# Linear attention with two routed feed-forward layers: block table on GpSimd, one-step rounding, the last logits' scatter put first, the first router's first group turned earlier

**Profiler page.** How to read it: one execution, slowest core, us unless ns; L and a number is a source line. 1 busy time by engine, 2 the same in 40 slices (tenths; PEclk the granted TensorE clock), 3 DMA queues, 4 the chain that set the end, 5 groups by cost and what they waited for, 6 DMA issues and landing times.

```text
span 738.3 us, 13722 instructions
## 1 busy us (share of the span) xinstructions
PE 676.1 (92%) x4974; PEld 481.1 (65%) x4974; DVE 256.2 (35%) x755; ACT 262.0 (35%) x713; POOL 144.7 (20%) x140
## 2 busy tenths in 40 slices
PE   6999999999999847999933999999999999999993
PEld 3666666676666634666622777677667767776771
DVE  4666766766675681333326000010001001000100
ACT  4776666667665273333330111111111111111110
POOL 4112222131221002333320111111111111111111
PEclk9999999999999977999965899999999999999998
DMA  6446476466521704999976010101576010101000
GB/s 131 109 142 176 113 213 158 126 165 167 138 69 41 259 7 132 392 386 382 377 243 221 29 43 28 43 18 39 201 283 255 11 43 21 37 28 37 32 25 14
DMA packets 108974, 98.44 MB, mean 133 GB/s; under 512 B 76616, under 2 KB 81752, under 8 KB 108928
## 3 DMA queue, kind: packets, MB, share of 16 engines
q1 hardware_dynamic: 97088, 86.89, 36.8%
q0 software_dynamic: 5200, 10.58, 4.6%
q10 hardware_dynamic: 6640, 0.34, 0.6%
HBM read 89.82 MB, written 12.62 MB: 139 GB/s over the span
## 4 chain that ended last, share of the span: by engine, by line
PE 86%; DMA 5%; DVE 3%; issue 2%; ACT 1%; POOLq 0%; POOL 0%; ACTq 0%; DVEq 0%
PE out_ps L1423 20%; PE pS L1410 16%; PE out_ps L1248 8%; PE ring L1221 6%; PE pS L1187 6%; PE ring L1410 5%; PE out_ps L1454 4%; PE pS L1434 4%; PE pS L1207 3%; PE ring L1259 2%; PE ring L1371 2%; PE ring L1168 2%; DMA x_mid<-gate_pairs 1%; PE ring L1269 1%; ACT pT L695 1%
## 5 line engine op out<-in xcount | busy, mean ns | idle before, releaser
L1423 PE MATMUL out_ps<-w,probs 128*128 128x512 f32 x272 | 119.5, 592 | 0.0
L805 ACT ACTIVATE probs<-pS 128x256 f32<-128x256 f32 x66 | 25.4, 385 | 235.0 <-PE pS L1410 235.0
L1410 PEld LDWEIGHTS pS<-probs,w 128*128 128x128 f32 x816 | 95.5, 195 | 8.7 <-issue 7.6
L1410 PE MATMUL pS<-probs,w 128*128 128x128 f32 x816 | 95.7, 277 | 0.7 <-ACT probs L771 0.7
L1423 PEld LDWEIGHTS out_ps<-w,probs 128*128 128x128 f32 x272 | 50.4, 190 | 56.9 <-issue 56.9
L695 ACT COPY pT<-ring 128x384 f32<-128x384 f32 (+2 forms) x128 | 58.1, 493 | 71.1 <-PE ring L1221 70.3
L1143 DVE TENSOR_SCALAR pT<-out_ps,this_gate 128x512 f32<-128x512 f32 x22 | 16.5, 750 | 189.7 <-PE out_ps L1423 189.7
L719 ACT ACTIVATE probs<-pS,nmax 128x128 f32<-128x128 f32 (+3 forms) x128 | 66.2, 533 | 3.8 <-DVE nmax L921 2.7
L921 DVE TENSOR_REDUCE nmax<-pS 128x2 f32<-128x256 f32 (+1 forms) x64 | 51.3, 822 | 44.9 <-PE pS L1195 34.9
L609 POOL DMA_INDIRECT probs<-x_mid,next_ids x34 | 34.0, 1001 | 145.2 <-PE ring L1371 132.8
L1248 PE MATMUL out_ps<-pT,w 128*64 128x128 f32 (+3 forms) x896 | 60.6, 271 | 0.8 <-DVE w L912 0.8
(11 more groups left out here) (229 smaller groups left out, 901.4 us busy)
## 6 DMA issues: line engine op xcount, KB each, us to landing
w<-in_moe_w_dram SPq DMA_DIRECT2D x104, 512.0 KB, 8.5
x<-in_moe_w_dram SPq DMA_DIRECT2D x24, 512.0 KB, 10.0
x_mid<-x SPq DMA_DIRECT2D x8, 640.0 KB, 5.7
w<-in_q_dram SPq DMA_DIRECT2D x32, 128.0 KB, 2.4
w<-in_v_dram SPq DMA_DIRECT2D x32, 128.0 KB, 2.5
w<-in_k_dram SPq DMA_DIRECT2D x30, 128.0 KB, 2.5
probs<-x_mid,next_ids POOLq DMA_INDIRECT x34, 3.4
w<-in_q_dram SPq DMA_DIRECT2D x16, 32.0 KB, 2.6
```

Source lines behind the costliest of these rows:

```text
L1410: last = nc.tensor.matmul(h_ps[f // 2][:, f % 2 * U:(f % 2 + 1) * U], w1_sb[n][:, c, f * P:(f + 1) * P], xT[:, c, :], start=c == 0, stop=c ...
L1423: last = nc.tensor.matmul(y_ps[:, :], hT[:, f, :], w2_sb[n][:, f, :], start=f == 0, stop=f == FC - 1)
```

**Old kernel.**

| what | value |
|---|---|
| median of three executions | 740.94 us |
| the profiled execution's own time / its span | 740.07 us / 738.3 us |
| TensorE matmul busy | 676.1 us (92%) |
| VectorE / ScalarE / GpSimd busy | 256.2 / 262.0 / 144.7 us |
| mean granted TensorE clock | 0.958 of full |
| attention, until the first router's first products | 0 to 243.4 us |
| first router, until the first unit's products | 243.4 to 289.5 us |
| layer 0 | to about 380 us |
| second router, until the first unit's products | about 380 to 406.8 us |

**Computes.**

```python
# q, k, v: (4, 8, 576, 64); N = 2304 rows, C = 512, E = 8 experts, F = 1024
scores = where(causal, -1e9, q @ k.T / sqrt(D));  a = softmax(scores)
mem = (phi(q) @ M_prev) / (phi(q) . z_prev + 1e-6)          # phi = elu + 1
x = g * mem + (1 - g) * (a @ v)                              # (N, C) after the heads are joined

# first routed layer: only rows with x @ w_skip > 0, one expert each
e = argmax(x @ w_gate);  gate = softmax(x @ w_gate)[e]
x[rows] = x + gate * (relu(x @ w1[e]) @ w2[e])

# second routed layer: all rows, one expert each
logits = (x / |x|) @ (emb / |emb|).T / tau
e = argmax(logits);  gate = softmax(logits)[e]
out = gate * (relu(x @ w1[e]) @ w2[e])
```

**Modification.** Five things are altered. The product of `in_unit` and `block_of` (the block half of `id_hot`) is made by GpSimd and not by VectorE, at both routers, and TensorE waits for it by its own semaphore. Rounding of `hi` is one VectorE instruction with two operations in place of two instructions. After the last unit of layer 0, GpSimd scatters the last logits first and the last rows second; the load of `lg_mid` no longer waits for the last rows, and the second store of the gates does. TensorE turns the first group of x right behind the last output turn, ahead of the embedding, into three banks of `pS` and one of the ring, once the additions of the first three batches are made. ScalarE alone copies these four banks, and the second group's turns wait for all four copies.

```diff
+        xr0_ps = [pS[:, 512 * n:512 * n + GT * P] for n in range(3)] + [ring[len(ring_jobs) % 3]]
...
@@ load_products (SyncE)
-                sp.wait_ge(rows_stored, total * 32 + 32 + LG_STORES)
+                sp.wait_ge(rows_stored, total * 32 + 16 + LG_STORES)
...
@@ GpSimd
             for l in range(2):
+                pool.wait_ge(units_made[l], 1)
+                pool.tensor_tensor(id_hot[l][:, :, 0, :], in_unit[l], block_of[:, :].unsqueeze(2).to_broadcast([P, J, MAXUS[l]]),
+                                   ALU.mult).then_inc(blocks_named[l], 1)
...
                     pool.wait_ge(last_named, 1)
+                    pool.wait_ge(z_kept, total + 2)
                     pool.wait_ge(y_kept[0], total + 1)
                     take_waits(pool)
-                    scatter_rows(x_mid[:, :], yrow_wide[0:UNIT[0], :], past_last[0:UNIT[0], 0:1], rows_stored, NP2)
-                    pool.wait_ge(z_kept, total + 2)
-                    take_waits(pool)
                     scatter_rows(lg_mid[:, :], lrow_last[0:UNIT[0], :], past_last[0:UNIT[0], 0:1], rows_stored, NP2)
+                    scatter_rows(x_mid[:, :], yrow_wide[0:UNIT[0], :], past_last[0:UNIT[0], 0:1], last_stored, NP2)
...
@@ ScalarE
-                        for c in range(0, KC, 2):
+                        for c in range(0, KC, 2 if g else 1):
                             act.wait_ge(r_turned, g * KC + c + 1)
-                            nc.scalar.copy(xTr[g % 2][:, c, :], xr_ps[c][:, :]).then_inc(r_kept_act, 1)
+                            nc.scalar.copy(xTr[g % 2][:, c, :], (xr_ps if g else xr0_ps)[c][:, :]).then_inc(r_kept_act, 1)
...
+                else:
+                    act.wait_ge(last_stored, 16)
                 act.wait_ge(r_summed[l], 1)
                 act.dma_start(x_mid.rearrange("(j p) c -> p j c", p=P)[:, :, C:C + 2], gate_pairs[:, :, :]).then_inc(gates_stored, 16)
...
@@ VectorE
+                    dve.wait_ge(added, NP)
                     dve.wait_ge(emb_turned, 1)
...
-                            for c in range(1, KC, 2):
+                            for c in range(1, KC if g else 0, 2):
...
-                rlink(nc.vector.tensor_scalar(hi[:, :], hi[:, :], ROUND, None, ALU.add))
-                rlink(nc.vector.tensor_scalar(hi[:, :], hi[:, :], ROUND, None, ALU.subtract))
+                rlink(nc.vector.tensor_scalar(hi[:, :], hi[:, :], ROUND, ROUND, ALU.add, ALU.subtract))
...
-                dve.wait_ge(units_made[l], 1)
-                nc.vector.tensor_tensor(id_hot[l][:, :, 0, :], in_unit[l], block_of[:, :].unsqueeze(2).to_broadcast([P, J, MAXUS[l]]),
-                                        ALU.mult).then_inc(hots_made[l], 1)
...
@@ TensorE
-                    if g:
-                        pe.wait_ge(r_kept_dve if c % 2 else r_kept_act, 2 * (g - 1) + c // 2 + 1)
+                    if g >= 2:
+                        pe.wait_ge(r_kept_dve if c % 2 else r_kept_act, 2 * (g - 2) + c // 2 + (1 if c % 2 else KC + 1))
+                    dst = xr_ps[c] if g else xr0_ps[c]
...
-            pe.wait_ge(added, NP)
+            pe.wait_ge(added, (B - 1) * PB)
+            pe.wait_ge(pkept, prob_job(NP - 1, NS - 1, 1) + 1)
+            turn_x(0)
             pe.wait_ge(consts_made, 2)
             pe.wait_ge(small_loads, 16 * SMALL)
             for c in range(KC):
                 last = nc.tensor.transpose(embT_ps[:, c, :], emb[:, c * P:(c + 1) * P], ident[0:E, 0:E])
             last.then_inc(emb_turned, 1)
-            turn_x(0)
-            pe.wait_ge(emb_kept, 1)
+            pe.wait_ge(added, NP)
+            pe.wait_ge(r_kept_act, KC)
             for g in range(1, G + 2):
                 if g < G:
                     turn_x(g)
+                if g == 1:
+                    pe.wait_ge(emb_kept, 1)
...
+                pe.wait_ge(blocks_named[l], 1)
                 for j in range(J):
-                    pe.wait_ge(hots_made[l], j + 2)
+                    pe.wait_ge(hots_made[l], j + 1)
```

More of the change, by code:

```diff
@@ L330, in attention_and_two_routed_ffns @@
         units_made = [sem(f"units_made{n}") for n in range(2)]
+        blocks_named = [sem(f"blocks_named{n}") for n in range(2)]
         rows_named = [sem(f"rows_named{n}") for n in range(2)]
@@ L341, in attention_and_two_routed_ffns @@
         last_named = sem("last_named")
+        last_stored = sem("last_stored")
         y_turned = sem("y_turned")
@@ L1299, in turn_x @@
                 for c in range(KC):
-                    if g:
-                        pe.wait_ge(r_kept_dve if c % 2 else r_kept_act, 2 * (g - 1) + c // 2 + 1)
+                    if g >= 2:
+                        pe.wait_ge(r_kept_dve if c % 2 else r_kept_act, 2 * (g - 2) + c // 2 + (1 if c % 2 else KC + 1))
+                    dst = xr_ps[c] if g else xr0_ps[c]
                     for t in range(GT):
-                        last = nc.tensor.transpose(xr_ps[c][:, t * P:(t + 1) * P], x[:, g * GT + t, c * P:(c + 1) * P],
+                        last = nc.tensor.transpose(dst[:, t * P:(t + 1) * P], x[:, g * GT + t, c * P:(c + 1) * P],
                                                    ident[:, :])
@@ L1307, in logits @@
             def logits(g):
-                pe.wait_ge(r_kept_act, 2 * g + 2)
-                pe.wait_ge(r_kept_dve, 2 * g + 2)
+                pe.wait_ge(r_kept_act, KC + 2 * g)
+                if g:
+                    pe.wait_ge(r_kept_dve, 2 * g)
                 if g >= 2:
```

**Forecast.** It took the bound to differ at three places: TensorE's gap after attention, the first sorting, and the second router's store of the gates. 2.3 + 0.5 + 0.1 = 2.9 us gave 738.0 us, in 736.6 to 739.7.

**After the run.** New time over old: 0.9951, so close to no change.

The changed kernel took 737.76 us (median of six executions, 736.30 to 738.49) against 741.09 us for the kernel before in the same job (740.38 to 742.25). The ratio is 0.9951 with a 95% interval of 0.9936 to 0.9965: faster by 3.3 us by the medians, by 2.6 to 4.7 us by the interval. The profiled execution of the kernel before (740.07 us, span 738.3) was quicker than all six timed ones, and that of the changed kernel (738.40 us, span 736.7) was among the slowest of its own. So the spans differ by only 1.6 us, and the traces are compared stage by stage.

A forecast was written before the change was run, and what follows sets the result against it.

The forecast's parts named there:

- The main step of the forecast: End of attention: first group of x turned in TensorE's gap, second group starting 2.5 us earlier; counted as 2.3 us.
- one step failed: First sorting: block-table product on GpSimd takes 2.2 to 2.8 us, table products run unpaced in 1.6, ending 0.3 us earlier.
- a small one had the sign wrong: Last logits' scatter: waits for its logits in either order and starts no earlier, 0 to 0.2 us gained.
- if the turns stayed slow: End of attention: turns in the gap still run at the slow pace, leaving 1.4 us of the gain.
- The full case: End of attention: sixteen turns fit the gap, copies end about 244.6, second group starts 2.5 us earlier.
- its way to slower: GpSimd and VectorE's compares hinder each other, product 5 us then 4, slow stretch moves to second group: 742 us; slower 0.04.
- The rounding in one step: First sorting: the rounding step gives 0.2 us more.
- faster sorting: Second router: the store of the gates, 9.11 us, ends the wait at 400.62, so faster sorting buys nothing.
- Layer 1 was to pass the gain on: Layer 1: TensorE alone, so it passes on the summed gain of 2.9 us.

The follow-up runs named there:

- the head alone: Kernel before with only the first group of x turned behind the last output turn, its banks and ScalarE's four copies: 737.05 us, ratio 0.9947.

**Why the prediction was right.**

The time was forecast as 738.0 us and came out at 737.76. The main step of the forecast held, one step failed, and a small one had the sign wrong. That the two numbers are only 0.3 us apart is in part luck: the gain was forecast as 2.9 us, the steps found in the traces add up to 2.2 to 2.4 us, and the medians say 3.3.

The main cause is the first group of x turned in the gap behind the last output turn. With that part alone the kernel took 737.05 us against 740.61 before, ratio 0.9947 (0.9934 to 0.9961); with everything but that part it took 741.20, ratio 1.0004 (0.9991 to 1.0016). The router's first products started 2.83 us earlier behind the last output turn. The forecast saw 2.5 us, or 1.4 if the turns stayed slow, and counted 2.3. The full case came, and a little more, since ScalarE's four copies were done at 244.3 us and not at 244.6.

What the forecast left vague is why. In the kernel before, TensorE idled from 241.57 to 243.41 us while VectorE made the last batch's terms and added them into x, and TensorE's granted clock was then 0.77 in the mean from 244 to 250 us; after the change it was 1.00. Turns whose results nobody reads, put into that gap with all else as before, brought 1.4 us (739.50 against 740.91, ratio 0.9970, 0.9958 to 0.9982), and started the router's products 1.55 us earlier. So somewhat over half of the 2.83 us is a clock that no longer falls to 1.2 GHz, and 1.28 us is work taken off the path. The page "TensorE: Matmul & The Clock Gate" of the Trainium skill, section "What's actually happening", says that the array's clock follows how busy it has been recently, 1.2 GHz when idle and 2.4 when busy. The traces agree: a mean of 0.77 behind the empty gap and of 1.00 behind the filled one.

The step that failed is the product of the block table on GpSimd. The forecast let the table products wait for GpSimd and then run unpaced, ending 0.3 us earlier. For that it put them at 1.6 us, and no row shows such a time, as the compares paced them in every trace. GpSimd was faster than forecast (1.69 us, not 2.2 to 2.8), yet the lists were ready 0.44 us later, counted from the start of the table of units (6.29 us against 5.85; with the product back on VectorE it was 5.85 again). VectorE's twenty compares, which wait for nothing of GpSimd's, took 4.46 us in place of 3.01, and they still paced the table products, which took 2.97 us as before. With the product made twice the compares took 5.93 us and the kernel 739.72. So the compares all but stand still while GpSimd multiplies: without the 1.10 us product ahead of them they began 1.02 us earlier behind the start of the table of units, and took 1.45 us longer. The forecast had this only as its way to slower, as a product of 5 us and a time of 742, and not as a sure cost of half a microsecond. The page "SBUF — State Buffer" of the Trainium skill, section "SBUF: two separate sides", says that GpSimd and VectorE's instructions that use the second port share an exclusive lock, and that "the other fully blocks". The compares agree with it, inasmuch as two to three of them overlapped each 1.69 us, where undisturbed they follow each other every 0.15 us or so. That the lock is the mechanism, and not something else that the two engines share, no run here shows.

The rounding in one step gave 0.22 us at the first router, as forecast: from the router's first products to the table of units it was 21.85 us after and 22.07 before.

The last logits' scatter was forecast at 0 to 0.2 us of gain, on the ground that it waits for its logits in either order. That ground held (it starts about 1.0 us behind them in both), but the sign did not: from the logits' copy to the loaded logits it took 6.36 to 6.55 us with the rows' scatter behind, and 6.17 to 6.21 where the rows had gone first. With the old order put back the kernel took 737.42 us, the same time.

At the second router faster sorting was to buy nothing, as the store of the gates ends the wait. It did so in the changed kernel (9.85 us, until 399.01, with the lists ready at 398.1). In four variants with a store of 8.6 to 8.8 us the lists came last, by 0.1 to 1.1 us; the two are close to even, and which is last changes with the store.

Layer 1 was to pass the gain on. In the two compared traces it did: from the first gather to the end of the kernel took 336.9 us in both. With the head alone it took 337.6, mainly because its first 48 products took 8.35 us and not 7.42. This is the row of the chain of waits, in the kernel before:

```profile
406.81 7.42 PE pS L1410 x48
```

And with the head alone:

```profile
403.06 8.35 PE pS L1419 x48
```

In the second and third unit the same 48 products took 5.36 us. The granted clock was 0.50 to 0.54 in the first ten microseconds from the gather on, in all eight traces, and 1.00 in the second and third unit. So the first unit starts slow in every kernel, and how long it stays slow varies.

Up to the second router the head's 2.83 us and the rounding's 0.22, less the product's 0.44 and the scatter's 0.2 to 0.4, make 2.2 to 2.4 us; the medians say 3.3, with an interval from 2.6. The rest stays open. Two things that vary from trace to trace are larger than the small parts of the change. One is the store of the gates: in the compared pair it began 2.35 us earlier but took 9.85 us in place of 9.11, so the gather behind it started only 1.60 us earlier, which is the difference of the two spans. The other is layer 0. In the five traces with the head it took 102.5 to 103.3 us from the lists to the last logits; in the three without, 103.4 to 104.1. The difference lies in the last two or three units, which wait for the landing of earlier scatters while weights are being loaded (5.8 to 6.6 us in the chains of the first, 6.8 to 7.2 in the others). In the compared pair itself it is only 0.2 us (103.3 and 103.4), and one trace a kernel does not show whether the head causes it.

**What to carry to other kernels.**

Look for work that is ready while TensorE waits for another engine. It saves its own time and, where the clock fell behind the gap, that of the work behind it as well; here these were 1.28 and 1.55 us. A filler that computes nothing useful tells the two apart in one run. Before work is moved from VectorE to GpSimd, look at what VectorE does meanwhile: here short bfloat16 compares followed, and of GpSimd's 1.69 us 1.45 came back as theirs. Before two transfers are reordered, look whether the one put first was ready and held up by the other; here it was not, and the new order gained nothing.

**What the runs showed of the hardware.**

A GpSimd product of 900 bfloat16 elements in each of 128 partitions took 1.69 us and one of 540 took 1.09, while VectorE took 1.10 and 0.72 for the same work. In the trace the time in which VectorE's compares stand still is booked as busy time of one very long compare, and not as idle time. This is the view by line of the compares in the changed kernel (minimum, median and maximum in ns):

```profile
L1062 DVE TENSOR_SCALAR t_both<-row_idx,lo x40: 227/241/1684, 269.4 to 397.1; 128x64 bf16<-128x64 bf16 x20, 128x128 bf16<-128x128 bf16 x20
```

And in the kernel before:

```profile
L1056 DVE TENSOR_SCALAR t_both<-row_idx,lo x40: 236/244/251, 273.3 to 399.5; 128x64 bf16<-128x64 bf16 x20, 128x128 bf16<-128x128 bf16 x20
```

The mean of such a group hides it; the maximum shows it.
